# Gated scan, token mixer and two MLPs on one core: order of VectorE's and ScalarE's work at the mixing, and the shape of VectorE's branch

## The diff under test

Four edits. In the mixing of batches 1 to 3 the first three differences of u stand between VectorE's fourth and fifth additions, where they stood behind the sixth. In the mixing of batch 0 two banks of the turned u change places, and TensorE's wait ahead of the next tile's `turn_k` asks for one difference less, with the rest of that wait ahead of `scores`. In the last batch ScalarE's table load, with its wait for the gain, and VectorE's row statistics go behind the relu and the rest of the fourth up projection. VectorE's whole body after the flag becomes a function `rest()`, emitted twice: once in the branch of a zero flag, which now comes first, and once behind the slow part.

```diff
         def turn_ps(b):
-            return [banks[n] for n in ((5, 6, 7, 2, 3, 4) if b else (2, 3, 4, 5, 6, 7))]
+            return [banks[n] for n in ((5, 6, 7, 2, 3, 4) if b else (2, 3, 4, 6, 5, 7))]
...
-                act.preload_act_table_set("natural_log_exp_and_others")
-                act.wait_ge(gain_loaded, 16)
                 for m in range((B - 1) * STEPS, LAST):
                     relu_hidden(m)
                     kk, s = divmod(m - MLP1_END, STEPS)
+                    if m == (B - 1) * STEPS + 3:
+                        use_logs()
+                        act.wait_ge(gain_loaded, 16)
...
             def mix_tokens(b):               # VectorE's
...
-                for j in range(NT):
+                for j in range(ST + 1):
                     add_mixed(b, j)
-                for i in range(2 * CT):
+                for i in range(CT):
                     rest_u(b, i)
-                if second >= TILES:
-                    row_stats(2 * b - 1)
+                for j in range(ST + 1, NT):
+                    add_mixed(b, j)
+                for i in range(CT, 2 * CT):
+                    rest_u(b, i)
...
+            def rest():
+                add_state(0)
+                rest_x(0)
+                mask(1, 0)
+                mask(1, 1)
...
+                for m in range((B - 1) * STEPS, LAST):
+                    rest_hidden(m)
...
+                    if m == (B - 1) * STEPS + 3:
+                        row_stats(2 * (B - 1) - 1)
...
+                add_x2(4 * B - 1)
...
             flagged = dve.value_load(flag[0:1, 0:1], min_val=0, max_val=P * 16)
-            with dve.If(flagged > 0):
+            with dve.If(flagged < 1):
+                rest()
+            with dve.Else():
                 slow_dve(dve)
-            add_state(0)
-            rest_x(0)
...
-            add_x2(4 * B - 1)
+                rest()
...
                         if j == 0:
                             for i in range(CT, 2 * CT):
                                 turn_u(b, i)
                             if b == 0:
-                                pe.wait_ge(u_split, 2 * CT - 1)
+                                pe.wait_ge(u_split, 2 * CT - 2)
                         if j:
                             down(m - 2)
                         turn_k(n, 0)
+                        if n == NT:
+                            pe.wait_ge(u_split, 2 * CT - 1)
                         scores(n, 0)
```

More of the change, by code:

```diff
@@ L1415, in keep_flag, with step @@
                 nc.vector.tensor_copy(flag[:, :], flag_ps).then_inc(flag_set, 1)
+            def rest():
[3 more added lines that the diff above has]
+                mask(1, 1)
+                sum_turns(2)
+                abs2(3)
+                log_step(2)
+                log_scan(2)
+                add_state(1)
+                rest_x(1)
+                round_turns(2)
+                wrap(2)
+                mask(2, 0)
+                mask(2, 1)
+                grown_qk(2)
+                hat(4, 0)
+                carry_turns(2)
+                ratio0(3)
+                inverse_check(3)
+                hat(4, 1)
+                ratio_step(3)
+                add_state(2)
+                rest_x(2)
+                mask(3, 0)
+                mask(3, 1)
+                half_turn(3)
+                hat(5, 0)
+                sum_turns(3)
+                hat(5, 1)
+                rest_x(3)
+                add_state(3)
+                log_step(3)
+                log_scan(3)
+                mask(4, 0)
+                mask(4, 1)
+                rest_piece(dve, 1)
+                abs2(4)
+                ratio0(4)
+                inverse_check(4)
+                wrap(3)
+                add_state(4)
+                carry_turns(3)
+                rest_x(4)
+                grown_qk(3)
+                mask(5, 0)
+                mask(5, 1)
+                log_step(4)
+                hat(6, 0)
+                hat(6, 1)
+                ratio_step(4)
+                log_scan(4)
+                rest_x(5)
+                half_turn(4)
+                offset_turns(4)
+                sum_turns(4)
+                rest_tok_hidden(0, 0)
+                rest_tok_hidden(0, 1)
+                wrap(4)
+                rest_piece(dve, 2)
+                add_mixed(0, 0)
+                add_mixed(0, 1)
+                add_mixed(0, 2)
+                carry_turns(4)
+                abs2(5)
+                add_mixed(0, 3)
+                rest_u(0, 0)
+                rest_u(0, 1)
+                rest_u(0, 2)
+                add_mixed(0, 4)
+                add_mixed(0, 5)
+                rest_piece(dve, 5)
+                rest_u(0, 3)
+                rest_u(0, 4)
+                rest_u(0, 5)
+                grown_qk(4)
+                rest_hidden(0)
+                mask(6, 0)
+                hat(7, 0)
+                ratio0(5)
+                mask(6, 1)
+                hat(7, 1)
+                rest_hidden(1)
+                inverse_check(5)
+                rest_piece(dve, 3)
+                log_step(5)
+                log_scan(5)
+                add_state(6)
+                rest_hidden(2)
+                ratio_step(5)
+                rest_piece(dve, 6)
+                rest_hidden(3)
+                rest_hidden(4)
+                half_turn(5)
+                offset_turns(5)
+                sum_turns(5)
+                mask(7, 0)
+                grown_qk(5)
+                wrap(5)
+                mask(7, 1)
+                hat(8, 0)
+                abs2(6)
+                carry_turns(5)
+                rest_hidden(5)
+                hat(8, 1)
+                rest_piece(dve, 4)
+                add_state(7)
+                rest_hidden(6)
+                ratio0(6)
+                log_step(6)
+                inverse_check(6)
+                rest_hidden(7)
+                log_scan(6)
+                ratio_step(6)
+                rest_piece(dve, 7)
+                for b in range(B):
+                    if b:
+                        mix_tokens(b)
+                    for j in range(0 if b else 2, NT):
+                        if b + 1 < B:
+                            def step(i):
+                                rest_hidden(b * STEPS + 4 * j + i)
+                            slot((b + 1) * NT + j, step)
+                for m in range((B - 1) * STEPS, LAST):
+                    rest_hidden(m)
+                    kk, s = divmod(m - MLP1_END, STEPS)
+                    half = m // FT
+                    if m % FT == 1 and half > 2 * B - 2:
+                        if half <= 2 * B:
+                            add_u(half - 1)
+                        else:
+                            add_x2(half - 1)
+                    if m == (B - 1) * STEPS + 3:
+                        row_stats(2 * (B - 1) - 1)
+                    if m % FT == 2 and 2 * B - 2 < half <= 2 * B:
+                        row_stats(half - 1)
+                    if kk < 0:
+                        if s in (2, 4, 6):
+                            rest_piece(dve, 1 + PER_MLP + s // 2)
+                        if s == 5:
+                            variances(0, 0, B - 1)
+                        if s == 8:
+                            rstd(0, slice(0, B - 1))
+                            normalise(0, 0)
+                        if s == 9:
+                            normalise(0, 1)
+                        if 12 <= s < 18:
+                            rest_turned(0, s - 12)
+                        if s == STEPS - 1:
+                            rest_piece(dve, 2 + PER_MLP + CT)
+                    else:
+                        if kk == 0 and s in (1, 4):
+                            rest_piece(dve, 3 + PER_MLP + CT + s // 4)
+                        if kk == 0 and s == 2:
+                            variances(1, B - 1, B)
+                        if kk == 0 and s == 4:
+                            rstd(1, slice(B - 1, B))
+                        if kk + 1 < B:
+                            if s in (4, 5):
+                                normalise(kk + 1, s - 4)
+                            if 7 <= s < 13:
+                                rest_turned(kk + 1, s - 7)
+                add_x2(4 * B - 1)
```

## The program it belongs to

```python
# attention: a gated complex scan, 4 x 8 heads, 768 steps, 48 x 48 state
mag = np.sqrt(a_re * a_re + a_im * a_im)
scale = np.minimum(mag, 0.999) / (mag + 1e-06)
for t in range(S):
    new_re = ar * S_re - ai * S_im            # ar, ai: a * scale at step t
    new_im = ar * S_im + ai * S_re
    S_re, S_im = (new_re + kv, new_im)        # kv: outer product of k[t], v[t]
    y[:, :, t] = np.einsum('bhd,bhde->bhe', q[:, :, t], S_re)
# token mixing and first MLP, x is y as [4, 768, 384]
h = np.maximum(xt @ w_tok1, 0.0) @ w_tok2     # xt: x with time and channel exchanged; 768 -> 256 -> 768
u = x + h.transpose(0, 2, 1)
x = u + np.maximum(u @ w_ch1, 0.0) @ w_ch2    # 384 -> 1536 -> 384
# layer norm and second MLP
xn = (x - mu) / np.sqrt(var + 1e-06) * g_ln
out = x + np.maximum(xn @ w2_ch1, 0.0) @ w2_ch2
```

## The kernel as it stood

| what | before |
|---|---|
| median of 3 runs | 873.05 us (872.68 to 874.61) |
| the profiled execution's own time | 874.4 us |
| its span | 872.5 us |
| TensorE matmul (PE) busy | 821.1 us, 94%, x6902 |
| VectorE (DVE) busy | 473.5 us, 54%, x811 |
| ScalarE (ACT) busy | 419.7 us, 48%, x758 |
| GpSimd (POOL) busy | 26.8 us, 3% |
| mean granted TensorE clock | 0.994 |

### Its profile

One profiled execution on the slowest core, in us unless ns is written; L12 is line 12 of the kernel. 1 busy time (PEld: TensorE's weight loads), 2 busy tenths in 40 slices (PEclk: granted clock), 3 DMA queues, 4 the chain that ended last, 5 costly groups with the idle time before them and its releaser, 6 DMA issues.

```text
span 872.5 us, 16497 instructions
## 1 busy us (share of the span) xinstructions
PE 821.1 (94%) x6902; PEld 800.6 (92%) x6902; DVE 473.5 (54%) x811; ACT 419.7 (48%) x758; POOL 26.8 (3%) x39
## 2 busy tenths in 40 slices
PE   0598899999999999999999899999999999999998
PEld 0487899999899999899999899999999999999998
DVE  7988888877677868567733544353133223312122
ACT  8988788776387776476732422222112112211111
POOL 1011000100001000010000000000000000000000
PEclk9999999999999999999999999999999999999999
DMA  9999654664326645244426200000020002000000
GB/s 354 227 153 212 170 129 95 104 151 117 55 49 103 140 94 121 54 74 92 92 38 223 76 1 1 1 1 28 1 82 1 29 1 82 28 1 28 1 28 28
DMA packets 46700, 71.15 MB, mean 82 GB/s; under 512 B 5024, under 2 KB 38048, under 8 KB 46112
## 3 DMA queue, kind: packets, MB, share of 16 engines
q1 hardware_dynamic: 46624, 70.09, 34.1%
HBM read 42.86 MB, written 8.26 MB: 59 GB/s over the span
## 4 chain that ended last, share of the span: by engine, by line
PE 54%; DVE 1%; DMA 1%; SPq 0%; issue 0%; ACT 0%
PE bank L376 17%; PE bank L378 17%; PE bank L377 17%; PE bank L1748 1%; PE bank L1653 1%; DMA rows<-hats 1%; PE bank L1671 0%; PE bank L1675 0%; PE bank L1641 0%; SPq L535 0%; DVE turned_x L1385 0%; PE bank L1688 0%; DVE stats L1331 0%; PE bank L1801 0%; DVE hats L1231 0%; DVE qk_t L1218 0%
## 5 line engine op out<-in xcount | busy, mean ns | idle before, releaser
L842 ACT ACTIVATE hidden<-bank 128x384 fp32r<-128x384 f32 x192 | 94.0, 490 | 349.5 <-PE bank L378 349.4
L1306 DVE SCALAR_TENSOR_TENSOR hidden<-bank,hidden 128x384 fp32r<-128x384 f32 x192 | 106.1, 553 | 258.4 <-ACT hidden L842 258.4
L378 PE MATMUL bank<-ch,hidden 128*128 128x384 f32 x576 | 192.8, 335 | 0.0
L376 PE MATMUL bank<-ch,hidden 128*128 128x384 f32 x576 | 192.7, 335 | 0.0
L377 PE MATMUL bank<-ch,hidden 128*128 128x384 f32 x576 | 192.4, 334 | 0.0
L376 PE MATMUL bank<-turned_x,ch 128*128 128x384 f32 x288 | 102.8, 357 | 8.1 <-DVE turned_x L1385 6.4
L376 PEld LDWEIGHTS bank<-ch,hidden 128*128 128x128 f32 x576 | 108.1, 188 | 0.9 <-DVE hidden L1306 0.5
L377 PEld LDWEIGHTS bank<-ch,hidden 128*128 128x128 f32 x576 | 108.1, 188 | 0.0
L378 PEld LDWEIGHTS bank<-ch,hidden 128*128 128x128 f32 x576 | 108.1, 188 | 0.0
L378 PE MATMUL bank<-turned_x,ch 128*128 128x384 f32 x288 | 97.2, 338 | 0.0
L377 PE MATMUL bank<-turned_x,ch 128*128 128x384 f32 x288 | 96.9, 336 | 0.0
(11 more groups left out here) (176 smaller groups left out, 1439.8 us busy)
## 6 DMA issues: line engine op xcount, KB each, us to landing
rows<-hats SPq DMA_DIRECT2D x120, 128.5 KB, 4.7
a_t<-in_a_rows_dram SPq DMA_DIRECT2D x18, 384.0 KB, 5.3
qk_t<-in_qk_rows_dram SPq DMA_DIRECT2D x18, 384.0 KB, 5.7
v_t<-in_v_cols_dram SPq DMA_DIRECT2D x24, 192.0 KB, 5.0
plain_ch<-in_moe_w_ch_dram SPq DMA_DIRECT2D x6, 768.0 KB, 8.4
out_dram<-x_u SPq DMA_DIRECT2D x24, 192.0 KB, 1.9
x_kept_dram<-x_u SPq DMA_DIRECT2D x18, 192.0 KB, 3.1
x_u<-x_kept_dram SPq DMA_DIRECT2D x18, 192.0 KB, 3.2
```

The source lines that it names most:

```text
L376: nc.tensor.matmul(ps, lhs_h, rhs_h, start=first, stop=False, skip_group_check=True)
L378: return nc.tensor.matmul(ps, lhs_l, rhs_h, start=False, stop=final, skip_group_check=True)
L842: nc.scalar.activation(hid_h[:, m % NHID, :], hid_ps[m % 2][:, 0:HALF], ACT.Relu).then_inc(hidden_rounded, 1)
L1306: nc.vector.scalar_tensor_tensor(out=hid_l[:, m % NHID, :], in0=hid_ps[m % 2][:, 0:HALF], scalar=0.0, in1=hid_h[:, m % NHID, :].bitcast(F3 ...
```

## On the chip

New time over old: 0.9825, so faster.

| | before | after |
|---|---|---|
| median, same chip | 874.31 us (6 runs, 872.68 to 876.64) | 859.34 us (6 runs, 858.04 to 859.83) |
| ratio | | 0.9825, 95% interval 0.9807 to 0.9842 |
| the profiled execution's own time | 874.4 us | 859.33 us |
| its span | 872.5 us | 857.5 us |
| mean granted TensorE clock of it | 0.994 | 0.999 |

The account below looks back on a forecast made before the run. Apart from its first stretch the kernel was taken as bound by TensorE, 821.1 of 872.5 us busy. Terms 6.3 + 0.4 + 1.3 + 1.0 - 0.4 = 8.6 us gave 864.5 us, range 861.5 to 868.0.

Parts of the forecast that it names:

- Mixing of batches 1 to 3: TensorE's three waits of 2.1 us for the first three differences of u go with the new order: 6.3 us gained.
- The flag: VectorE, falling through instead of jumping over the slow body, starts about 2.5 us sooner; 1.0 us counted as gain.
- Last batch: Without table load and statistics ahead, the first rest of hidden ends near 485.2 instead of 486.5: 1.3 us gained.
- Bank swap: In batch 0's mixing, TensorE's wait of 1.0 us ends one difference (0.55 us) earlier: 0.4 us gained.
- The jump at the end: VectorE's jump over the second copy, at the very end beside the last store, costs 0.4 us.
- The feared way to slower: Doubled body makes VectorE wait 3.0 us for code at some five places, about 879 us; chance of slower 0.04.

## Afterwards

### Why the prediction was wrong

The prediction summed the waits that the change takes from TensorE and came to 8.6 us. 15.0 us were measured. **The main cause: behind a standstill of TensorE of about 2 us the granted clock often falls to half for about 3.4 us, and the kernel before loses 1.7 us with each fall.** The profiled run before has three such falls, the one after none, and TensorE's busy time is 5.1 us less with the same matmuls.

- **The missing term: the clock.** This is the step that failed: the sum priced each of TensorE's waits at its own length and put what a wait does to the clock at nothing. Over 77 runs of the kernel before, on four chips, the mean granted clock was most often 0.990 (11 runs, mean 877.1 us), 0.992 (24 runs, 875.0 us) or 0.994 (24 runs, 873.3 us): each 0.002 of clock, which is one fall (1.7 of 872 us), is 1.9 us of time. The changed kernel's runs have 0.998 to 1.000. From 0.9925, the median of before on another chip, to 0.9985 is 0.006, or 5.2 us, out of the 15.0.
- **That idle time brings the falls, shown.** Six kernels with the old mixing order were profiled, with 18 waits of 2.1 us; behind 15 of them the clock fell. Seven with the new order: 21 places, no fall. In the old order with nine throw-away matmuls in the wait, so that TensorE waits as long but isn't idle: three places, no fall, and 2.2 us faster (ratio 0.9971, 0.9952 to 0.9989). This accounts for two of the three falls of the profile before. The third, at 93 us, stood behind a wait of 1.83 us that the change leaves: unfilled, that wait was followed by a fall in 8 of 12 profiles and not in that of the changed kernel. Why it spares the changed kernel is open. The Trainium skill, page "TensorE: Matmul & The Clock Gate", Part 1, says that the clock depends on how busy TensorE has been recently; the runs agree.
- **Mixing of batches 1 to 3, forecast 6.3 us: right as a wait.** The new order alone brought 9.4 us (ratio 0.9887, 0.9863 to 0.9911); its clock rose by 0.0045, 3.9 us, which leaves 5.5 for the waits. Turned back in the changed kernel it cost 10.4 us.
- **The flag, forecast 1.0 us: too small, but by less than the times suggest.** I took the stretch to be paced by three engines in turn and gave two thirds of VectorE's 3.0 us back. The doubled body alone brought 3.0 us (ratio 0.9973, 0.9954 to 0.9993), 1.3 of it clock; one body put back into the changed kernel cost 2.1 us at nearly the same clock. VectorE's copy comes 4.96 us behind the flag's (46.42, 51.38) before and 1.87 us (46.95, 48.82) after. From TensorE's first matmul to the one behind its 1.83 us wait it is 60.02 us before (32.71, 92.73) and 56.81 after (32.84, 89.65), 3.2 us less. Of these 1.7 are the standstill for issue near 83 us, which the forecast did not have; 1.5 are left for the flag, so half of VectorE's 3.0 us was given back.
- **The standstill for issue near 83 us, 1.7 us, not in the sum.** It is in the profile before and not in the one after. Five of six profiles with VectorE's body single have it and three of eight with the body doubled, all three of them the changed kernel with something else altered. So the change may make it rarer, or its absence in the profile after was luck; no run separates the two.
- **Last batch, forecast 1.3 us: right.** The wait fell from 1.7 to 0.3 us; alone 1.4 us (ratio 0.9986, 0.9969 to 1.0004).
- **Bank swap, forecast 0.4 us: right as a row, nothing in the time.** The wait fell from 1.0 to 0.5 us; alone the time was 875.47 against 873.06 us (ratio 1.0017, 0.9994 to 1.0040).
- **The jump at the end, forecast 0.4 us against.** From the end of VectorE's last addition to the end of the span it is 2.65 us before and 3.06 after. No run isolates it.
- **The feared way to slower, VectorE waiting for code of a doubled body,** did not come: the body that runs is fallen into, and VectorE doesn't stand still there. It came in another form when the copies were ordered the other way: VectorE stood still for 6.46 us at the flag, and the kernel took 876.68 us, 2.8 us more than before (ratio 1.0033, 1.0019 to 1.0046). The Trainium skill, page "Runtime: NRT & Kernel Launch", section "Instruction fetch mechanics", has a reason: "Branching breaks sequential prefetch." The runs agree on taken jumps, though the profile calls the standstill only "issue"; that the farther one costs more is theirs alone.

The two profiled spans differ by 15.0 us: 5.1 of TensorE's busy time, lost at half clock, 6.4 of waits in the mixings of batches 1 to 3, 1.4 in the last batch, 0.5 at the bank swap and 1.7 of the standstill for issue. Everything else, the shorter waits behind the flag, the later end and some small new waits, cancels to 0.1 us. What could have warned: the page of before shows a clock of 9 in every slice, which hides a fall of 3.4 us; the mean of 0.994 on 872.5 us doesn't, it says that 5.2 us are lost, and windows of 1 to 4 us behind each wait show where.

### What to carry to other kernels

On a kernel bound by TensorE, price a standstill of about 2 us at its length plus 1.7 us for the fall that may follow (here behind 15 of 18 waits of 2.1 us and 8 of 12 of 1.83 us), and look for it in narrow windows of granted clock. If a wait can't be taken away, throw-away matmuls into a free bank keep the clock up; for three waits that brought 2.2 us, where taking the waits away brought 9.4. Put the case that really runs first in a branch, so that it is fallen into, even if code is doubled for it.

### What the runs showed of the hardware that I had not expected

- A fall does not follow every gap. The gap of 1.83 us ahead of the last product of the first mixing was followed by half clock in the profile of before (93 to 97 us) and by none in that of the changed kernel, where it is as long; and the wait of 2.1 us of the last mixing had no fall in three of six profiles. Where the clock falls, it is at half for about 3.4 us in most cases, which loses 1.7 us, and for about 7 us in some. The length of the gap does not settle which: about 7 us stood behind gaps of 1.6, 2.8 and 4.9 us, about 3.4 us behind one of 4.1 us.
- TensorE can stand still for issue for 1.4 to 2.8 us inside a run of matmuls that wait for nothing, near 83 us, in some kernels' profiles and not in others. One profiled run with 2.8 us of it, and a fall of the clock behind it, took 863.9 us where most runs of the same kernel took 858 to 860. Moving transfers did not settle why; that stays open.
- A taken jump of VectorE cost it 1.5 to 3.0 us over the slow part and 6.5 us over more code, a branch fallen into nothing.
